# Routing groups of six chunks, one y buffer, a reordered start, and small DVE operands in PSUM, in a fused attention and expert kernel

**Trace summary.** The page is one execution under the profiler, slowest core; times in us unless marked ns, Lnnn a source line. Parts: engine busy times, 40 slices in busy tenths (PEclk is TensorE's granted clock), DMA queues, the critical chain, the costliest instruction groups (busy, mean ns, idle before and its releaser), DMA issues.

```text
span 908.3 us, 17085 instructions
## 1 busy us (share of the span) xinstructions
PE 860.6 (95%) x5314; PEld 780.6 (86%) x5314; DVE 437.1 (48%) x876; ACT 246.7 (27%) x521; POOL 408.4 (45%) x290
## 2 busy tenths in 40 slices
PE   4989889879999999999999999999999999999996
PEld 3878878759899999998998889999889999899995
DVE  6898999844445435354334554233233233233221
ACT  2322233211222122221223343233233233233221
POOL 9576677404757445372601222522522522522523
PEclk9998999989999999999999999999999999999998
DMA  5977877632453353318112000110100100000000
GB/s 147 211 218 205 220 216 227 224 113 72 148 183 106 112 183 113 114 40 318 45 36 87 10 19 9 44 25 3 45 22 6 43 21 5 35 0 0 35 1 36
DMA packets 48988, 83.92 MB, mean 92 GB/s; under 512 B 6816, under 2 KB 27040, under 8 KB 48544
## 3 DMA queue, kind: packets, MB, share of 16 engines
q1 hardware_dynamic: 35808, 60.59, 22.3%
q10 hardware_dynamic: 10048, 13.04, 4.5%
q0 software_dynamic: 3072, 9.46, 2.9%
HBM read 65.92 MB, written 17.15 MB: 91 GB/s over the span
## 4 chain that ended last, share of the span: by engine, by line
PE 72%; issue 13%; DVE 9%; POOL 3%; DMA 1%; SPq 0%; POOLq 0%; ACT 0%; DVEq 0%; ACTq 0%
PE bank L1332 10%; PE bank L1334 10%; PE bank L1333 9%; PE bank L1410 5%; PE bank L1411 5%; PE bank L1412 5%; PE bank L1429 5%; PE bank L1430 5%; PE bank L1431 5%; PE bank L1357 3%; DVE am L692 2%; PE bank L1220 2%; POOL glo L607 2%; PE bank L1260 2%; DVE k_s L682 1%
## 5 line engine op out<-in xcount | busy, mean ns | idle before, releaser
L607 POOL TENSOR_TENSOR glo<-gf,ghi 128x512 fp32r<-128x512 f32 x96 | 124.0, 1292 | 302.7 <-ACT ghi L1163 302.7
L954 DVE TENSOR_SCALAR he<-he 128x512 f32<-128x512 f32 x96 | 41.0, 427 | 240.0 <-ACT he L1181 240.0
L1429 PE MATMUL bank<-wout_hi,ghi 128*128 128x384 f32 x376 | 126.5, 336 | 0.3 <-issue 0.3
L1430 PE MATMUL bank<-wout_lo,ghi 128*128 128x384 f32 x376 | 126.2, 336 | 0.0
L1431 PE MATMUL bank<-wout_hi,glo 128*128 128x384 f32 x376 | 126.2, 336 | 0.0
L1181 ACT ACTIVATE he<-bank 128x512 f32<-128x512 f32 x96 | 57.4, 598 | 252.6 <-PE bank L1412 252.6
L1410 PE MATMUL bank<-x2hi,win_hi 128*128 128x512 f32 x288 | 115.0, 399 | 0.0
L1411 PE MATMUL bank<-x2lo,win_hi 128*128 128x512 f32 x288 | 113.5, 394 | 0.0
L1412 PE MATMUL bank<-x2hi,win_lo 128*128 128x512 f32 x288 | 113.3, 393 | 0.0
L1332 PE MATMUL bank<-w_sb,hThi 128*128 x248 | 85.7, 346 | 1.2 <-issue 1.2
L1334 PE MATMUL bank<-w_sb,hTlo 128*128 x248 | 83.2, 335 | 0.0
(11 more groups left out here) (185 smaller groups left out, 1553.8 us busy)
## 6 DMA issues: line engine op xcount, KB each, us to landing
w_raw_up<-w SPq DMA_DIRECT2D x12, 768.0 KB
w_raw_down<-w SPq DMA_DIRECT2D x12, 768.0 KB
w_raw<-w SPq DMA_DIRECT2D x24, 256.0 KB
xg<-x_sorted ACTq DMA_DIRECT2D x31, 193.0 KB, 2.5
y_rows<-ye ACTq DMA_DIRECT2D x31, 192.5 KB, 2.5
k_in<-kT SPq DMA_DIRECT2D x48, 96.0 KB, 2.7
r_in<-rT SPq DMA_DIRECT2D x48, 96.0 KB, 3.0
kn_in<-kn SPq DMA_DIRECT2D x24, 192.0 KB
```

Of the source, the lines that this page charges most:

```text
L607: pool.tensor_tensor(glo[f % GS][:, :], gf[f % 2][:, :], ghi[f % GS][:, :].bitcast(F32), ALU.subtract).then_inc(s.g_lo, 1)
L1429: pe.matmul(to, ghi[f % GS][:, rows], wout_hi[:, f, :], start=(f == 0), stop=False)
L1430: pe.matmul(to, ghi[f % GS][:, rows], wout_lo[:, f, :], start=False, stop=False)
```

**Timings so far.**

| | us |
|---|---|
| median of 3 runs | 912.14 (909.02 to 915.13) |
| the profiled execution's own time | 909.97 |
| its span | 908.3 |
| PE busy | 860.6 |
| DVE busy | 437.1 |
| POOL busy | 408.4 |
| ACT busy | 246.7 |

**Task.**

```
# 1. linear attention, 4 batches x 8 heads x 768 tokens x 48 channels, float32
for t in range(768):
    y[t]  = r[t] @ (state + (u * k[t]) outer v[t])
    state = w * state + k[t] outer v[t]          # w per head and channel, 0.85 to 0.95
x = y as [3072 tokens, 384]
# 2. one expert of 8 for each token
logits = x @ w_gate;  e = argmax(logits);  gate = softmax(logits)[e]
x = gate * (relu(x @ w1[e]) @ w2[e])             # w1 [8, 384, 1024], w2 [8, 1024, 384]
# 3. a dense layer pair
out = elu(x @ w_in) @ w_out                      # w_in [384, 2048], w_out [2048, 384]
```

**Change tried.** The constants of a group change from three chunks to six: groups are made at c = 0 for the whole batch before, in the last batch at c = 4 for its first four chunks, and at the end for its last two; that is five groups. PE makes the ranks ahead of `inside`, and DVE does `place` ahead of `xT`. `xt` holds twelve chunks instead of six and lies where `w_raw` lies, so SP issues the load for the third expert behind all scatters, ahead of seven of the fills. There is one y buffer: `old` waits for `xT` of the chunk before. One table `pw` is built in the PSUM bank that this frees and copied to SBUF (`pw_sb`); r is scaled with it, k with it read backwards. `l_max`, `best` and `rev_e` lie in PSUM. The start is reordered on all engines: DVE clears k, r and `am` of the first slot, SP loads v of chunk 0 ahead of k and r of chunk 1, DVE scales chunk 0 ahead of `pw_kd`, PE makes the scores of chunk 0 ahead of the transposes, and POOL makes the routing's small tables behind the first batch. All loops of POOL and PE over batches are unrolled. WARM is 34.

```diff
-WARM = 20
+WARM = 34
+XT = 2 * NC
+LAST = 4
-        xt = at("xt", [P, NC, DX], F32)
+        x_ring, x_ring_end = arena(nc, raws_at)
+        xt = x_ring("xt", [P, XT, DX], F32)
-        ps_y = [view(2 + i, 512).rearrange("p (g t) -> p g t", g=G) for i in range(2)]
+        ps_y = view(2, 512).rearrange("p (g t) -> p g t", g=G)
+        pw = view(3, 512).rearrange("p (g t) -> p g t", g=G)
+        l_max = view(7, NC, NC * E)
+        best = view(7, NC, NC * E + NC)
+        rev_e = view(7, E, NC * E + 2 * NC)
...
         # SP
             def load_rk(n, slot, fresh):
-                if not fresh:
+                if fresh and slot == 0:
+                    sp.wait_ge(s.pads_v, 2)
+                elif fresh:
+                    sp.wait_ge(s.pads_in, 3)
+                else:
...
             load_rk(0, 0, True)
+            load_v(0, 0, True)
             batch(0, True, False)
...
-            load_raw(2, True)
             sp.wait_ge(s.fill_rows_ok, 1)
             fill(0, s.fill_in)
+            for c in range(XT):
+                sp.wait_ge(s.x_out[c], 16 * B // 2)
+            load_raw(2, True)
             for e in range(1, E):
                 fill(e, s.fills_in)
...
         # POOL
+                    if not last:
+                        if c and not fresh:
+                            scatter_x(b - 1, c - 1, b - 1)
+                        elif b > 1:
+                            scatter_x(b - 2, NC - 1, b - 2)
+                    elif c == 0:
+                        scatter_x(b - 2, NC - 1, b - 2)
+                    elif c < 4:
+                        scatter_x(b - 1, 2 * c - 2, b - 1)
+                        scatter_x(b - 1, 2 * c - 1, b - 1)
+                    elif c == NC - 1:
+                        for j in range(LAST):
+                            scatter_x(b, j, b)
+            r_times_k(0, 0, 0, True)
+            pool.wait_ge(s.tables_ready, 1)
+            keys(0, 0, 0, True)
+            for b in range(B):
+                batch(b, b == 0, b == B - 1)
+                if b == 0:
+                    routing_tables()
+            for c in range(LAST, NC):
+                scatter_x(B - 1, c, B)
...
         # DVE
+            for t in (k_in[0], r_in[0]):
+                dve.memset(t[:, :, :], 0.0).then_inc(s.pads_v, 1)
+            dve.memset(am[0][:, :, :, :], 0.0).then_inc(s.blocks_ok, 1)
...
-                dve.tensor_tensor(r_s[slot][:, :, :], r_in[slot][:, :, :], pw_r[:, :, :], ALU.mult).then_inc(s.scaled, 1)
-                dve.tensor_tensor(k_s[slot][:, :, :], k_in[slot][:, :, :], pw_k[:, :, :], ALU.mult).then_inc(s.scaled, 1)
+                dve.tensor_tensor(r_s[slot][:, :, :], r_in[slot][:, :, :], pw_sb[:, :, :], ALU.mult).then_inc(s.scaled, 1)
+                dve.tensor_tensor(k_s[slot][:, :, :], k_in[slot][:, :, :], pw_sb[:, :, ::-1], ALU.mult).then_inc(s.scaled, 1)
...
+                        choose(n - 1, 0, NC, b - 1)
+                    if last and c == LAST:
+                        choose(n - 1, 0, LAST, b)
                     own_term(n, (NC // 2) * b + c // 2, c % 2)
+                    if c == 0 and not fresh:
+                        place(0, NC, b - 1, b - 1, b > 2)
+                    if last and c == LAST:
+                        place(0, LAST, b, b, True)
                     x_columns(n, c % 2, fresh and c < 2)
+                    if fresh and c == 0:
+                        next_state(b, c)
+            link(dve.tensor_copy(pw_sb[:, :, :], pw[:, :, :]))
             scale(0, 0, 0, True)
+            link(dve.tensor_tensor(decay[:, :], wpow[:, 6, 0, :], wpow[:, 6, 0, :], ALU.mult))
+            dve.tensor_tensor(pw_kd[:, :, :], pw[:, :, ::-1], decay[:, :].unsqueeze(2).to_broadcast([P, G, C]), ALU.mult).then_inc(s.powers_done, 1)
+            scale(1, 0, 1, True)
+            dve.wait_ge(s.table_T, 1)
+            dve.tensor_copy(pw_kn[:, :, :, :].rearrange("p g a d -> p (g a d)"), bank[7][:, :]).then_inc(s.tables_ready, 1)
...
         # PE
                     heads(n, c % 2, 0, fresh and c == 0)
+                    if fresh and c == 0:
+                        tables()
+                        old(b, c, c % 2)
+                        own_sum(n, c % 2, True)
+                        inside(n, c % 2)
+                        new_state(b, c, c % 2).then_inc(s.old_done, 1)
+                        continue
+                    if c < NC - 1:
+                        new_state(b, c, c % 2)
+                    old(b, c, c % 2).then_inc(s.old_done, 1)      # waits xT_done of chunk n-1
+                    rows_logits(n - 1, (c - 1) % 2, fresh and c == 1)
+                    own_sum(n, c % 2, False)
+                    if c == 0:
+                        ranks(NC, b - 1)
+                    if last and c == LAST:
+                        ranks(LAST, b)
                     inside(n, c % 2)
```

More of the change, by code:

```diff
@@ L146, in build @@
         lgt = at("lgt", [P, NC, E], F32)
[L147 to L156, removed]
+        below_max = at("below_max", [P, NC, E], F32)
+        l_exp = at("l_exp", [P, NC, E + 1], F32)
+        l_sum = at("l_sum", [P, NC], F32)
+        cand = at("cand", [P, NC, E], F32)
+        hot = two(at, "hot", [P, 1 + NC, E], BF16)
+        rank_e = at("rank_e", [P, NC, E], F32)
+        rank = at("rank", [P, NC], F32)
+        pos_i = [at(f"pos_i{i}", [P, NC], I32) for i in range(3)]
         ltri = at("ltri", [P, P], BF16)
         allb = at("allb", [P, P], BF16)
-        rev_e = at("rev_e", [P, E], F32)
+        rev_in = at("rev_in", [P, E], F32)
         token = at("token", [P, NT], F32)
@@ L742, in choose @@
                 dve.tensor_tensor(hot[par][:, 1:1 + g, :], cand[:, 0:g, :], wide(best[:, 0:g], g), ALU.is_equal).then_inc(s.hot_done, 1)
-                if not last:
+                if group < B:
                     dve.wait_ge(s.hot_done, group + 1)
@@ L746, in choose, with place @@
                         dve.tensor_reduce(hot[1 - par][:, 0, :], hot[par][:, 0:1 + g, :].rearrange("p c e -> p e c"), AX.X, ALU.add)
-            def place(c0, g, group, par, used, first, to=None):
+            def place(c0, g, group, b, used):
+                par, s0 = group % 2, NC * (b % 2) + c0
                 dve.wait_ge(s.ranks_done, group + 1)
@@ L754, in place @@
                 dve.wait_ge(s.rank_done, group + 1)
-                if not first:
-                    for c in range(c0, c0 + g):
-                        dve.wait_ge(s.x_out[c], used)
+                if used:
+                    for slot in range(s0, s0 + g):
+                        dve.wait_ge(s.x_out[slot], 16)
                         dve.sem_inc(s.dve_turn, 1)
-                dve.scalar_tensor_tensor(pos_i[par if to is None else to][:, 0:g], best[:, 0:g], float(REG), rank[:, 0:g], ALU.mult, ALU.add).then_inc(s.pos_done, 1)
+                dve.scalar_tensor_tensor(pos_i[2 if group == B else par][:, 0:g], best[:, 0:g], float(REG), rank[:, 0:g], ALU.mult, ALU.add).then_inc(s.pos_done, 1)
                 dve.wait_ge(s.exps_done, group + 1)
@@ L1003, in expert_highs, with exps @@
                 act.activation(piece(w_sb, b, c, 0), piece(w_raw0, b, c, 1), ACT.Copy).then_inc(s.split_hi, 1)
-            def exps(n0, c0, g, group, used, first):
+            def exps(c0, g, group, b):
+                s0 = NC * (b % 2) + c0
                 act.wait_ge(s.below_max_done, group + 1)
-                if isinstance(group, int) and group == 0:
+                if group == 0:
                     act.wait_ge(s.sum_pad_ok, 1)
@@ L1073, in next_x @@
                 load_x(i, slot)
-            for c in range(NC):
-                act.wait_ge(s.x_out[c], 16 * B)
+            for c in range(XT):
+                act.wait_ge(s.x_out[c], 16 * B // 2)
             act.wait_ge(s.fill_in, 16)
@@ L1203, in _, with tables @@
         def _(pe):
-            pe.wait_ge(s.ident_ok, 6)
-            pe.wait_ge(s.powers_done, 1)
-            for g in range(G):
-                last = pe.transpose(bank[7][:, P * g:P * g + P], pw_kd[:, g, :], ident[:, :])
-            last.then_inc(s.table_T, 1)
-            pe.wait_ge(s.tables_ready, 1)
-            pe.wait_ge(s.pads_ok, 3)
+            def tables():
+                pe.wait_ge(s.ident_ok, 3)
+                pe.wait_ge(s.powers_done, 1)
+                for g in range(G):
+                    last = pe.transpose(bank[7][:, P * g:P * g + P], pw_kd[:, g, :], ident[:, :])
+                last.then_inc(s.table_T, 1)
             def heads(n, slot, use, fresh):
```

288 lines of the change are left out of this document (131 added, 157 removed).

**Forecast.** PE, busy 95% of the span, was taken as the bound. Start -3.5, attention -12.2 and routing end +7.6 gave -8.1: 901.9 us from the profiled run, 904.0 from the median; forecast 903, range 893 to 911.

**Outcome.** Run time went down by 0.8%.

The changed kernel takes 905.25 us (median of 20 runs, 899.89 to 911.84) against 912.15 us (20 runs, 908.69 to 916.14): a ratio of 0.992, interval 0.9898 to 0.9942. It is 0.8% faster, within the 1% that I counted as the same. The forecast of 903.0 was 2.2 us low, and its sign and range were right. The profiled execution has a span of 903.8 us, 4.5 less than before.

The account below looks back on a forecast made before the run.

Parts of the forecast that it names:

- Start: Up to chunk 2's first scores: one table instead of two and earlier loads, 3.5 us less, bounds 2 and 4.5.
- Small operands in PSUM: Routing groups in attention: `below_max` no longer waits, 0.18 instead of 2.24 us; moving the operands itself costs 0.
- the groups' 11.7 us: Attention: seven groups become four, each costing 1.35 us instead of 2.45, so 11.7 us saved.
- rival F: DVE's table and group instructions: reading PSUM costs 0.065 us more each, gain some 2.3 us smaller; 905 us, chance 0.04.
- Attention part: Steady chunks: 11.7 us from groups plus 3.7 from half-speed stretches less 3.2, so 12.2 us less, bounds 6 and 16.
- the 0.8 that I left: Attention groups: of PE's wait of up to 1.8 us for `hot`, 0.8 us stays.
- the 3.2 us: Attention chunks: without group stalls POOL and DVE run at their limits, 0.15 us more for each of 22 chunks.
- rival C: Attention: DVE and POOL become the bound, chunks take 6.1 us, 0.2 more for each of 22; 907 us, chance 0.15.
- Routing end: After attention: zero fills wait behind the weight loads, delaying the second tile's `xg`; 7.6 us more, bounds 3.7 and 10.
- Rival B: Routing end: fills do not wait for loads, 3.7 instead of 7.6 us; no steady DVE loss; 896 us, chance 0.17.
- y buffer and backward read: Attention: one y buffer costs nothing, and `k_s` reading the table backwards takes 0.68 us, as forwards.
- E: Attention: the backward read costs DVE up to 0.59 us more a chunk, so the kernel is slower; 916 us, chance 0.07.

**Why the prediction was right, and where not.**

**Start: right, 1.1 us too small** (-4.6 for -3.5). The path was the one named, each stage early: the copy and the first scores by 0.6 us, chunk 1 by 1.7, chunk 2 by 1.0. Of the wait for `v_in`, which was to be gone, 0.83 us remained.

**Small operands in PSUM: right, and undersized.** Predicted within the groups' 11.7 us, they are by themselves worth 14.8 to the kernel before and 12.9 to the kernel after. In the kernel before they take away the waits of `below_max`, and there the half-speed stretches are gone too. The two do not belong together as simply as I had it; two groups before, PE:

```profile
60.61 0.17 PE L1285 MATMUL bank<-hot,ltri 128*128 128x24 bf16 x1 [1.83 <-DVE hot L742]
...
80.37 0.19 PE L1285 MATMUL bank<-hot,ltri 128*128 128x24 bf16 x1 [1.49 <-DVE hot L742]
```

Ahead of the first, `below_max` took 2.24 us and the clock stayed at 1.00; ahead of the second it took 0.83, with a `k_s` of 1.75, and this is the one with half speed behind it. In the changed kernel without this part, three of the four late groups were late by `r_s` and `k_s`. So the sizes are shown, and why they are so large only in part.

The Trainium skill's rule in "VectorE: DVE Perf Modes", TRN2 errata, that an instruction reading PSUM pays more than one reading SBUF, does not show: `below_max` over 24 elements took at most 180 ns with `l_max` in PSUM and 182 and 183 with it in SBUF where POOL did not hold it up (the kernel with the late load of the weights), and `r_s` took 0.68 us from either. The 166 of the earlier trace rows, which the prediction used, is for 8 elements. By its own count of 45 instructions at 0.065 us rival F comes to 2.9 us, not 2.3. The waits themselves, up to 2.9 us with both inputs in SBUF (the `r_s` of 3.61, begun under one POOL product and held up to the end of the third) and none in 44 instructions with one in PSUM, agree with the Trainium skill's "SBUF — State Buffer", section on the two separate sides: a DVE instruction with two SBUF inputs and a GpSimd instruction that reads SBUF exclude each other for the whole of it.

**Attention part: the step that failed.** It gave 8.3 of 12.2. By chunks, three terms came out above their prediction: chunk 21 took 1.5 more than a plain one; the wait of 2.89 in chunk 22 was 2.1 over the 0.8 that I left; and 6.95 us at half speed in chunk 23 are 3.4 more than at full. Together 7.0. Against them the 3.2 us that I spread evenly over 22 chunks did not fall due there: plain chunks stayed at 5.76. The other three groups cost 2.06, 1.25 and 1.24, a mean of 1.52 for the 1.35 predicted. 7.0 less 3.2 is 3.8, the shortfall of 3.9 but for small terms. "No half clock inside it" and "waits of under 1 us before the ranks" were wrong: the step that failed is the 0.8 us left for each wait, and with it that no half speed would follow one. I had written that two scatters a chunk bring POOL to 6 us but that its products are a chunk ahead; the point missed is that POOL full is DVE's delay, not the late product. That is rival C in the last batch only, and the row it rested on, `k_s` at 1.75, came again at the same size. The experiments widen it: any chunk can have that bad luck (the scatters spread, nothing won; and with after's own attention code, in the kernel with the fills first, the first group had it and the last hardly), and taking DVE's table from PSUM removes it whole (9.2 us).

The moved ranks I had booked as part of a gain. With the ranks ahead of `inside` PE waits for `hot` even if DVE never waits for POOL (0.6 to 0.9 us in the kernel with the table in PSUM), and behind it they cost no wait. By the measured parts, 912.1 before -14.8 (small operands) -4.6 (start) +8.0 (late weights) would be 900.7, and after took 905.25: all that is left of the change, above all the groups of six as placed, would cost 4.6 us. This last is a difference of four numbers, the measured ones uncertain by some 2.5 us each, not a run of its own, and not shown.

**Routing end: mechanism right, 0.8 us too small.** `xg` was issued 17.0 us after the last landing, not 15: the seven fills took 8.46 us to issue and the last one 4.90 to land, where I had 4.3 and 1 behind the loads. Rival B (fills free of the loads) fell, as the same fills land in 2.22 us when issued ahead, but its path was close: SP's issue of loads and fills took 11.35 us, where it had 9.4, and the queue added 2.7. The half speed afterwards is there (a granted clock of 0.50 from 190.85 to 193.00), but its 1.1 us did not show: the rest takes 712.95 us, where the 712.61 of the earlier trace rows ended 0.3 short of the span's end. PE's idle time of 7.21 us was near the 8 given.

**y buffer and backward read: right.** 0.2 us of waiting for `xT`; nothing won by a second buffer; `k_s` at 0.68 us without POOL. E and F fell.

**Sum and median.** -8.1 was predicted for the profiled run and -4.5 came; the medians differ by 6.9. That the forecast of the median was off by no more than 2.2 us is in part luck: the terms of the profiled run were off by 1.1 one way and by 4.7 the other. The 20 runs of after lie over 12 us, those of before over 7, and the profiles of its near relatives show why they can: which groups wait long enough for the clock to fall differs between executions. Which groups did in the runs that were only timed is not known.

**What to carry over.**

Before an engine's products are called far enough ahead, ask who is locked out while it works: here POOL's spare time was DVE's, and DVE's was PE's. A DVE instruction with two SBUF inputs is cheap to free, by putting its constant operand in PSUM, and it should be done for all such instructions before order or buffers are touched; the same reordering was worth nothing clear of noise before this and 3.6 us after. When a large load is moved behind a wait on a shared queue, cost everything queued behind it, and also the small transfer on another queue that will share the engines with it.

**What the runs showed that I had not expected.**

- A 128-row load of `xg` took 2.45 us to land with quiet DMA engines and 6.37 to 6.71 us beside 3.1 MB of weights issued on another queue 2 us earlier.
- The clock did not fall by the length of the wait alone. In the attention parts of all profiles it fell behind every PE wait for `hot` of 1.90 us or more (1.90 to 3.59), and behind waits of 0.98 to 1.85 sometimes: in the kernel before behind 1.49 and 1.57 but not behind 1.83, in that kernel with the late load of the weights behind 1.50, 1.65, 1.84 and 1.85 but not behind 1.81, and with the ranks behind `inside` behind 1.26 and 0.98. What decides between these stays open.
- A DVE instruction over 24 to 48 elements with an operand in PSUM takes 0.18 to 0.21 us, as in SBUF, and the reversed read of 512 elements no more than a forward one.
